# Attention with two expert layers: the weighted sum in two lumps a pair, and sum guard and inverse ahead of the drain

## The edit

The nine parts of the weighted sum become two: all nine key tiles of the first half of the queries in slot 2, all of the second half in slot 6. ScalarE's copy of a finished half follows one slot after, as before. On DVE the sum guard and the inverse of tile i - 1 come at the start of slot i, ahead of the drain of tile i; before, the guard came after the drain and the inverse after the first transposed copy.

```diff
-            PV_AT = {0: (0, 0, 2), 1: (0, 2, 4), 2: (0, 4, 6), 3: (0, 6, KT),
-                     4: (1, 0, 2), 5: (1, 2, 4), 6: (1, 4, 6), 7: (1, 6, 8), 8: (1, 8, KT)}
+            PV_AT = {2: (0, 0, KT), 6: (1, 0, KT)}
...
-                    if exists(p - 1):
+                    if exists(p - 1) and i in PV_AT:
                         weighted(p - 1, *PV_AT[i])
...
-                    half, _, end = PV_AT[before_i]
+                    half, _, end = PV_AT.get(before_i, (0, 0, 0))
                     if end == KT and exists(before_p - 1):
                         copy_out(before_p - 1, half)
...
                 def slot(p, i):
-                    if exists(p):
-                        drain(p, i)
                     pair, tile = (p, i - 1) if i else (p - 1, QT - 1)
                     if exists(pair):
                         guarded_sum(pair, tile)
-                    turned = [(at, t[1], t[2]) for at, t in enumerate(slot_rounds(p, i), ROUND_AT[i])
-                              if t[0] == "p" and t[2] % PR]
-                    for k, (at, tile_pair, n) in enumerate(turned):
-                        if exists(tile_pair):
+                        inverse(pair, tile)
+                    if exists(p):
+                        drain(p, i)
+                    for at, (what, tile_pair, n) in enumerate(slot_rounds(p, i), ROUND_AT[i]):
+                        if what == "p" and n % PR and exists(tile_pair):
                             turned_copy(tile_pair, n, at)
-                        if k == 0 and exists(pair):
-                            inverse(pair, tile)
```

## The program it belongs to

```python
def _attn_ref(q, k, v):
    B, H, S, D = q.shape            # 4, 8, 1152, 64
    q_pool = q.reshape(B, H, S // 2, 2, D).mean(axis=3)
    scores = (1.0 / np.sqrt(D)) * np.matmul(q_pool, k.transpose(0, 1, 3, 2))
    scores = scores - np.max(scores, axis=-1, keepdims=True)
    attn = np.exp(scores)
    attn = attn / (np.sum(attn, axis=-1, keepdims=True) + 1e-09)
    return np.matmul(attn, v)
...
    x = attn_out.transpose(0, 2, 1, 3).reshape(B * S, H * D)
    x = (h * np.cos(h)) @ moe_w_out         # h = x @ moe_w_in
    return np.where(h > 0, h, np.exp(np.minimum(h, 0)) - 1) @ moe2_w_out   # h = x @ moe2_w_in
```

## Where the time went without the edit

| | before |
|---|---|
| median of 3 runs | 1435.69 us (1433.89 to 1436.79) |
| the profiled execution | 1437.5 us, span 1435.7 us |
| TensorE busy | 1376.6 us (96%) |
| DVE busy | 849.2 us (59%) |
| ScalarE busy | 666.5 us (46%) |
| GpSimd busy | 506.7 us (35%) |
| weighted sum on TensorE (line 403) | 171.8 us, 1152 records |
| drain on DVE (line 517) | 195.5 us, 144 times, 205.2 us idle before it, for the scores |

### Profiler output for the unedited kernel

The page is one execution under the profiler, slowest core; times in us unless marked ns, Lnnn a source line. Parts: engine busy times, 40 slices in busy tenths (PEclk is TensorE's granted clock), DMA queues, the critical chain, the costliest instruction groups (busy, mean ns, idle before and its releaser), DMA issues.

```text
span 1435.7 us, 22878 instructions
## 1 busy us (share of the span) xinstructions
PE 1376.6 (96%) x8336; PEld 1202.9 (84%) x8336; DVE 849.2 (59%) x1796; ACT 666.5 (46%) x1281; POOL 506.7 (35%) x530
## 2 busy tenths in 40 slices
PE   6999999999999999888999999999899999999998
PEld 5777777777777777678999999999899999999997
DVE  5656566666666656488777767679734343433333
ACT  5655565665566555355434434355523232322222
POOL 5555555555555553375111111137511111111110
PEclk9999999999999999899999999999999999999999
DMA  4011111111111111132000000013200000000000
GB/s 124 10 50 50 50 50 50 51 50 51 50 50 50 50 51 47 37 111 74 1 0 0 0 0 0 0 52 106 64 1 23 1 22 0 22 0 22 0 23 23
DMA packets 52368, 50.88 MB, mean 35 GB/s; under 512 B 2880, under 2 KB 37696, under 8 KB 52288
## 3 DMA queue, kind: packets, MB, share of 16 engines
q1 hardware_dynamic: 52288, 49.82, 11.6%
HBM read 45.09 MB, written 4.72 MB: 35 GB/s over the span
## 4 chain that ended last, share of the span: by engine, by line
PE 48%; DVE 8%; POOL 1%; issue 1%; ACT 0%; POOLq 0%; DVEq 0%
PE y_ps L768 24%; PE h_ps L745 24%; DVE act_out L934 3%; DVE act_out L941 2%; POOL arg L719 1%; DVE act_out L927 1%; DVE arg L916 1%; DVE act_out L949 1%; ACT w_in_hi L879 0%; DVE x_lo L909 0%; POOL w_out_lo L704 0%; ACT L838 0%; DVE g_lo L959 0%; POOL w_in_lo L704 0%; DVE stage L811 0%
## 5 line engine op out<-in xcount | busy, mean ns | idle before, releaser
L517 DVE TENSOR_SCALAR_CACHE_REDUCE probs<-score_ps 128x1152 f32<-128x1152 f32 x144 | 195.5, 1358 | 205.2 <-PE score_ps L351 205.2
L322 POOL TENSOR_SCALAR probs<-probs,exp_inv 128x1152 f32<-128x1152 f32 x144 | 177.1, 1230 | 247.0 <-DVE exp_inv L509 247.0
L745 PE MATMUL h_ps<-x_hi,w_in_hi 128*128 128x384 f32 x768 | 259.9, 338 | 4.1 <-DVE x_lo L909 4.1
L745 PE MATMUL h_ps<-x_hi,w_in_lo 128*128 128x384 f32 x768 | 259.7, 338 | 0.0
L745 PE MATMUL h_ps<-x_lo,w_in_hi 128*128 128x384 f32 x768 | 259.0, 337 | 0.0
L852 ACT ACTIVATE g_hi<-act_out 128x384 fp32r<-128x384 f32 x192 | 100.8, 525 | 245.5 <-DVE act_out L949 204.8
L351 PEld LDWEIGHTS score_ps<-k_t,q_t 128*128 128x128 f32 x960 | 161.6, 189 | 62.5 <-issue 59.8
L351 PE MATMUL score_ps<-k_t,q_t 128*128 128x384 f32 x960 | 208.0, 354 | 2.8 <-DVE probs L517 2.1
L365 PE MATMUL ring_ps<-ident,probs 128*128 128x128 f32 x1296 | 187.8, 280 | 21.2 <-POOL probs L322 20.7
L460 ACT ACTIVATE probs<-probs,neg_max 128x1152 f32<-128x1152 f32 x144 | 181.4, 1259 | 28.3 <-DVE probs L517 28.3
L921 DVE TENSOR_SCALAR arg<-h_ps 128x384 f32<-128x384 f32 x96 | 53.6, 558 | 235.9 <-PE h_ps L745 235.9
(11 more groups left out here) (63 smaller groups left out, 2230.4 us busy)
## 6 DMA issues: line engine op xcount, KB each, us to landing
k_raw<-in_k_dram SPq DMA_DIRECT2D x32, 288.0 KB, 5.1
q_raw<-in_q_dram SPq DMA_DIRECT2D x16, 576.0 KB, 6.2
v_raw<-in_v_dram SPq DMA_DIRECT2D x32, 288.0 KB, 3.2
stage<-in_moe_w_in_dram SPq DMA_DIRECT2D x32, 256.0 KB, 2.9
stage<-in_moe_w_out_dram SPq DMA_DIRECT2D x32, 256.0 KB, 2.7
out_dram<-stage SPq DMA_DIRECT2D x12, 192.0 KB, 2.1
out_dram<-stage SPq DMA_DIRECT2D x12, 128.0 KB, 2.3
out_dram<-stage SPq DMA_DIRECT2D x12, 64.0 KB, 1.9
```

The lines of the kernel that those rows point to most:

```text
L322: nc.gpsimd.tensor_scalar(probs[:, r, :], probs[:, r, :], exp_inv[:, r:r + 1], 1.0, ALU.mult, ALU.mult).then_inc(probs_made, 1)
L517: nc.vector.tensor_scalar(probs[:, r, :].rearrange("p (c n) -> p c n", c=3), score_ps[:, :, 0:CH], -SCORE_SCALE, None, ALU.mult, ALU.min, ...
L745: last = nc.tensor.matmul(h_ps[:, j % HR, 0:TB], w_in[w][:, c, j * P:(j + 1) * P], x_split[x][:, c, :], start=(i == 0), stop=(i == len(ste ...
```

## Timing with the edit

New time over old: 1.0057, so slower.

| | before | after |
|---|---|---|
| median | 1435.69 us (1433.89 to 1436.79) | 1443.55 us (1442.0 to 1443.73) |
| ratio to before | | 1.0057, 95% interval 1.0045 to 1.007 |
| profiled span | 1435.7 us | 1441.8 us |
| first product of the expert layers starts at | 599.8 us | 607.5 us |

The change costs 7.9 us. The whole of it lies in the attention: the expert layers begin 7.7 us later and then take 834.3 us, after 835.9 us before. The granted clock of the profiled runs is 0.993 before and 0.995 after, so the loss does not come from a lower granted clock.

A forecast was written before the change was run, and what follows sets the result against it. The prediction took the drain-to-drain loop to bound slots without a weighted sum, with other engines dry during lumps: 17.1 and 19.6 make 36.7 us a pair against 35.75, about 1 us more for 15 pairs, so 1451 us, range 1440 to 1463.

The forecast's parts named there:

- the forecast loss of 15 us: Attention stage: about 1 us more for each of 15 pairs, expert layers unchanged, 1451 us; slower given 0.82.
- four loops: Slots without a weighted sum: drain to drain 3.15 us, once in one stretch of a pair and three times in the other.
- That the loop is new only because of the lumps: Before the change TensorE sets the attention's pace, 3.92 us a slot, and DVE idles 1.51 us waiting for scores.
- The saving on TensorE: Weighted sum: seven groups fewer, each with about 0.15 us of its own, save some 1.1 us of TensorE a pair.
- guard, inverse and handovers about 0.4 us: Estimated link in the softmax loop, added to 1.41 and 1.35 us to make 3.15 us from drain to drain.
- the two stretches of a pair: Third slot's lump to the end of the seventh's, 17.1 us, and the other stretch, 19.6 us; together 36.7 us.
- the pair before: Nine slots of the kernel before: (372.6 - 301.1) / 2 = 35.75 us, the base for the 36.7 us.
- The counter-case of the prediction: Drain-to-drain loop hides behind TensorE, seven group overheads a pair come off: about 1420 us; faster by over 0.2% given 0.10.

## Looking back

### Why the prediction was right, and which term was too large

The direction and the mechanism were right; the forecast loss of 15 us was twice the 7.9 us measured. The drain is DVE's copy of a tile's scores out of PSUM. The softmax loop runs from one drain over the exponential on ScalarE and the sum guard and inverse on DVE to the next drain.

- **Main cause: in slots without a weighted sum the softmax loop is longer than TensorE's work.** From drain to drain these slots take 3.07 us (drain to exponential 1.40, exponential with its row sum 1.35, guard, inverse and handovers 0.32). TensorE has 2.80 us of work in such a slot with two rounds of keys or queries (two, where the prediction spoke of three), about 2.3 us in one with none, and cannot go ahead, since the scores have one buffer. TensorE's waiting for drains rose from 2.1 to 43.8 us. What shows it as the cause: with one more tiny DVE operation in the loop (3.26 us) a pair of heads takes 37.08 us and the expert layers start at 618.2 us; with the change as it is (3.07 us) 36.32 and 607.5; with the sum guard left out (2.88 us) 35.58 and 593.5. Either way 0.19 us of loop is worth about 0.75 us a pair, which is four loops, as many as the prediction counted in a pair. The last kernel takes 1428.5 us, 0.9945 of the kernel before, with the very same lumps.
- **That the loop is new only because of the lumps** was right too. The new DVE order with the weighted sum in nine parts took 1432.25 us (ratio 0.9962), with 5.0 us of waiting for drains. So the order alone gains 0.4%, and the lumps, put on top of it, lose about 1% (1.0057 against 0.9962).
- **The saving on TensorE** was forecast as some 1.1 us a pair from seven fewer groups at 0.15 us each. From the first product of a group to TensorE's next product, the parts of two key tiles take 1.12 us in most pairs, that of three 1.61 and that of one 0.64, together 10.09 us a pair before; the two lumps take 4.51 us each (forecast 4.5). That is 1.07 us less. TensorE's busy time fell by 17.4 us, 15.9 of it in the attention. The Trainium skill, page "TensorEngine Tiling (Array Packing)", section "Key Properties", says that changing the tiling mode drains TensorE; here the 128x64 weighted sums stand among 128x128 products, and the weight loads' issue waits ahead of the weighted sum, about one a group, went from 25.3 us (142 times) to 7.2 us (35 times), which fits it. What the engine does in these waits the profile does not say.

```profile
PEld o_ps L403 <- issue: 25.3, 142, 1.1
...
PEld o_ps L402 <- issue: 7.2, 35, 1.1
```

- **Two terms were mis-sized, each by about 0.3 us a pair.** The forecast was 0.95 us more for each of 15 pairs (36.7 against 35.75). In the traces pairs 2 to 15 lose 0.27 us each (36.05 to 36.32). The first term is "guard, inverse and handovers about 0.4 us", an estimate that no row of the kernel before gave, because there the two operations stand apart. It measured 0.32 us, so the loop is 3.07 and not 3.15 us. Four such loops a pair make 0.3 us: the two stretches of a pair were forecast at 17.1 and 19.6 us and measured 17.02 and 19.29, 36.31 us together (the forecast terms add up to 36.64 before rounding). The second term is the pair before, 35.75 us, read from two pairs. Pairs 2 to 15 take 35.28 to 38.80 us there, 36.05 on average, because slot 2 varies from 3.90 to 7.52 us; in ten of them TensorE waits 0.26 to 1.91 us in it for a tile that GpSimd has yet to scale. After the change each takes 36.31 to 36.35.
- **What the sum left out hid a part of this.** The 7.7 us by which the expert layers start later are 3.7 us of pairs 2 to 15, 2.4 us of the first pair (28.02 to 30.40), 1.4 us of the last (31.30 to 32.70 up to its last drain) and 0.2 us ahead of the first drain. The first pair was not in the sum, and the last cost more than the 0.95 us that each pair was given. Without the first pair's 2.4 us the time would have been about 1441 us, at the lower end of the range (1440): that it lies well inside is in part luck. Some 2.0 us of the first pair are not the loop's: its first three slots took 11.16 us, and 9.14 with the same DVE order and nine parts. There the second group of six score products took 2.29 us after the change and 1.34 before, while the first took 2.26 in both; the granted clock reads 1.00 in all these stretches. The products ahead of it are the same, and why it was slower stays open.
- **The counter-case of the prediction**, that the loop would hide behind TensorE and leave 1420 us, did not come about; leaving out the guard brought the schedule 15 of the 23.5 us towards it (1428.5 us).
- **Where the two lumps lose and the order gains apart from that:** with the old DVE order the lumps take 1472.86 us, since the inverse then comes after the first transposed copy, GpSimd scales later, and TensorE waits 57.9 us for scaled tiles. Putting guard and inverse between drain and copies took 1440.33 us: the drains came 2.83 us apart, but 16.6 us of waiting for GpSimd came back, and a pair took 36.30 us. So the place ahead of the drain was good for GpSimd and bad for the loop.

Left open: how much of the loss would remain if the loop were shorter than TensorE's 2.80 us with the inverse still early. No run had both.

### What to carry to other kernels

Evenly spread matmul work pays for itself by covering a cross-engine loop; before gathering it into lumps, add up the loop through the other engines for a slot that has none of it, and compare it with what TensorE has left there. Putting a small operation ahead of a large one on an in-order engine makes the large one inherit the small one's wait: look at which wait that is, and whether the loop closes through it. When a forecast is a small difference of long sums, a link for which no row has a duration can decide it, and so can the base: take the time before from the whole stage and not from two repeats, and count the first and the last repeat by themselves.

### What was not expected of the hardware

- A DVE operation on 128x1 elements inside a closed loop costs 0.19 us from start to start for its 0.15 us of busy time (341.46 to 341.65 after the change), and 0.19 us more or less in the loop moved a pair of heads by 0.76 us one way and 0.74 us the other (the start of the expert layers by 10.7 and 14.0 us).
- Gathering the weighted sum ends it in slot 6 and not in slot 8. By the program that frees the value buffers two slots earlier, and with them the input transfers queued behind. GpSimd's waiting for key and query transfers fell from 28.8 us before (9.8 and 19.0) to 4.8 us after (3.3 and 1.5), and to 4.3 us with the lumps and the old DVE order; with the new order and nine parts it was 58.5 us. So it goes with the lumps. TensorE's waiting for GpSimd's tiles fell from 20.7 to 1.5 us; with the new order but nine parts it stayed at 16.1. This gain was not in the forecast as a term of its own.

```profile
POOL q_sum L298 <- DMA q_raw<-in_q_dram: 19.0, 13, 2.9
...
POOL k_split L278 <- DMA k_raw<-in_k_dram: 9.8, 8, 2.1
...
POOL k_split L277 <- DMA k_raw<-in_k_dram: 3.3, 2, 2.0
...
POOL q_sum L297 <- DMA q_raw<-in_q_dram: 1.5, 1, 1.5
```
